# Gate columns one expert per Fourier batch, batches written out, and an early load of the second layer's weights

**Trace summary.** How to read it: one execution, slowest core, us unless ns; L and a number is a source line. 1 busy time by engine, 2 the same in 40 slices (tenths; PEclk the granted TensorE clock), 3 DMA queues, 4 the chain that set the end, 5 groups by cost and what they waited for, 6 DMA issues and landing times. The chain is left out here.

```text
span 2786.7 us, 79268 instructions
## 1 busy us (share of the span) xinstructions
PE 2592.2 (93%) x21956; PEld 2246.2 (81%) x21957; DVE 1634.3 (59%) x5417; ACT 1138.8 (41%) x2732; POOL 758.5 (27%) x715
## 2 busy tenths in 40 slices
PE   7878748999999999999999949999999999999997
PEld 4555547888888888888888838888888888888886
DVE  6877565777787877777878723333333333333332
ACT  1545553545454544454555413333333333333332
POOL 0688751222222222222222201111111111111111
PEclk9888758999999999999999979999999999999999
DMA  7454662222222222222221351111111111111110
GB/s 294 167 174 146 235 195 74 77 75 79 78 79 74 76 73 76 76 79 78 78 73 61 138 202 49 46 50 45 49 47 45 49 49 45 51 45 49 46 45 18
DMA packets 97770, 243.12 MB, mean 87 GB/s; under 512 B 17469, under 2 KB 40009, under 8 KB 90960
## 3 DMA queue, kind: packets, MB, share of 16 engines
q1 hardware_dynamic: 66400, 163.59, 18.7%
q0 software_dynamic: 29040, 75.94, 7.6%
q10 hardware_dynamic: 2176, 2.11, 0.3%
HBM read 144.14 MB, written 101.24 MB: 88 GB/s over the span
## 5 line engine op out<-in xcount | busy, mean ns | idle before, releaser
L1416 PE MATMUL m_y_ps<-wall,m_h 128*128 x9888 | 1131.9, 275 | 7.1 <-ACT m_h L1482 3.4
L1392 PE MATMUL m_h_ps<-m_xT,wall 128*128 128x256 f16 x9888 | 1117.5, 273 | 6.7 <-issue 3.4
L1416 PEld LDWEIGHTS m_y_ps<-wall,m_h 128*128 128x128 f16 x9888 | 961.4, 98 | 141.7 <-issue 12.6
L1392 PEld LDWEIGHTS m_h_ps<-m_xT,wall 128*128 x9888 | 968.6, 98 | 123.3 <-issue 7.9
L1482 ACT ACTIVATE m_h<-m_h_ps 128x512 f16<-128x512 f32 x824 | 484.6, 598 | 869.2 <-PE m_h_ps L1392 866.6
L1589 DVE SCALAR_TENSOR_TENSOR m_h<-m_h_ps,m_h 128x512 f16<-128x512 f32 x824 | 550.7, 689 | 377.4 <-ACT m_h L1482 362.1
L1765 POOL DMA_INDIRECT rows<-m_xout,m_dest x206 | 233.8, 1135 | 848.0 <-DVE m_xout L1673 814.6
L1765 POOL DMA_INDIRECT out<-m_xout,m_dest x206 | 200.3, 973 | 964.9 <-ACT m_xout L1490 931.5
L526 POOL DMA_INDIRECT rows<-rowbuf,dest x192 | 244.7, 1274 | 138.4 <-ACT rowbuf L569 89.0
L1501 ACT ACTIVATE m_sq<-m_y_ps 128x256 f32<-128x256 f32 x206 | 77.0, 379 | 358.1 <-PE m_y_ps L1416 358.1
L1490 ACT ACTIVATE m_xout<-m_y_ps,m_sc 128x256 f32<-128x256 f32 x412 | 172.2, 471 | 115.6 <-DVE m_sc L1625 104.5
(11 more groups left out here) (221 smaller groups left out, 1737.9 us busy)
## 6 DMA issues: line engine op xcount, KB each, us to landing
m_xin<-rows SPq DMA_DIRECT2D x206, 258.0 KB, 2.6
wall<-in_x_fold SPq DMA_DIRECT2D x16, 1536.0 KB, 8.0
m_wf<-in_moe_w SPq DMA_DIRECT2D x32, 512.0 KB, 5.5
w_parts<-m_wparts SPq DMA_DIRECT2D x16, 1024.0 KB, 8.8
wall<-w_parts SPq DMA_DIRECT2D x16, 1024.0 KB, 14.6
wall<-in_moe_w SPq DMA_DIRECT2D x28, 512.0 KB, 7.1
w2t<-in_w_turned SPq DMA_DIRECT2D x16, 512.0 KB, 4.3
rows<-m_xout,m_dest POOLq DMA_INDIRECT x206, 3.0
```

The lines of the kernel that those rows point to most:

```text
L1392: last = t.matmul(h_ps[:, f // 2, f % 2, :], w[:, wp, c, f * P:(f + 1) * P], xT[:, par, xp, c, :], start=(n == 0), stop=(n == 3 * KC - 1))
L1416: last = t.matmul(y_ps[:, r, 0:cols], h[:, par, hp, f, r * P:(r + 1) * P], w[:, wp, f, 0:cols], start=(n == 0), stop=(n == 3 * FC - 1))
```

**Starting point.**

| what | value |
|---|---|
| median of 3 runs | 2789.58 us |
| profiled execution, its own time | 2788.53 us |
| its span in the trace | 2786.7 us |
| PE busy | 2592.2 us (93%) |
| DVE busy | 1634.3 us (59%) |
| ACT busy | 1138.8 us (41%) |
| POOL busy | 758.5 us (27%) |
| Fourier stage, up to the first rows of the first layer | 0 to 421 us |
| first layer, up to the first rows of the second | 421 to 1638 us |
| Fourier scatters (L526), 192 of them | 244.7 us, 1274 ns each |

**Computes.**

```python
def _attn_ref(x):                       # x: 8 x 3072 x 256
    X = np.fft.fft(x, axis=1)
    X = np.fft.fft(X, axis=2)
    return X.real.astype(np.float32)

def _moe_ref(x, w_gate, w1, w2):        # w1: 8 x 256 x 1024, w2: 8 x 1024 x 256
    logits = x @ w_gate
    expert_idx = np.argmax(logits, axis=1)
    ...                                 # gate_w: softmax value of the chosen expert
        h = np.maximum(xe @ w1[e], 0.0)
        out[mask] = gate_w[mask, None] * (h @ w2[e])

def _moe2_ref(x, expert_emb, tau, w1, w2):
    xn = x / (np.linalg.norm(x, axis=-1, keepdims=True) + 1e-06)
    en = expert_emb / (np.linalg.norm(expert_emb, axis=-1, keepdims=True) + 1e-06)
    logits = xn @ en.T / tau
    ...                                 # then as above
```

**Change tried.** The turned second weights (`w2t`) have one buffer of half an expert in place of two, and each batch from the second on computes the gate columns of one expert; VectorE keeps them in a new tile `wext` and copies them to the staged weights later. The batch loops of ScalarE, VectorE and TensorE are written out. In a batch VectorE makes four folds first and routes later, and TensorE's counts stand behind unit 6. Expert 6's weights (the fourth in order of preparation) are squared and split before the last routing. In the first layer ScalarE's queue loads the second layer's parts expert by expert behind each of the last eight blocks, the second layer waits for each expert alone, every expert gets at least one block, and SyncE and ScalarE write four paddings each.

```diff
+PREP_IN = {2: 0, B - 2: 1, B - 1: 2}
...
-        w_ready = [sem(f"w_ready{l}") for l in range(2)]
+        w_ready = [sem(f"w_ready{e}") for e in range(E)]
...
-    w2t = sb("w2t", [P, 2, KC, F // 2])
+    w2t = sb("w2t", [P, KC, F // 2])
+    wext = sb("wext", [P, E, FC * E])
... SyncE, Fourier stage
+            for b in range(1, B - 1):
+                if b + 2 < B:
+                    next_x(b + 2, 0)
+                    next_x(b + 2, 1)
+                load_w2t(b - 1, 1)
+                load_w2t(b, 0)
+                if b in (1, 3):
+                    for q in range(2):
+                        load_w((b - 1) // 2, q)
...
             load_expert(2)
-            load_expert(3, turned=False)
-            for r in range(2):
-                load_w2t(3, r)
-            load_expert(4, turned=False)
-            load_expert(5, turned=False)
-            for r in range(2):
-                load_w2t(4, r)
-            load_expert(7, turned=False)
-            load_expert(6, turned=False)
-            for r in range(2):
-                load_w2t(5, r)
+            load_expert(3)
+            load_w2t(E - 2, 1)
+            load_w2t(E - 1, 0)
+            load_expert(4)
+            load_expert(5)
+            load_expert(7)
+            load_w2t(E - 1, 1)
+            load_expert(6)
             sp.wait_ge(sm["table"], 1)
             pad_rows(sp, k, rows0, sm["pad_out"])
-            for i in (6, 7):
-                for r in range(2):
-                    load_w2t(i, r)
... VectorE, a batch
-                ahead(0)
-                spectrum(b, 0)
-                ahead(1)
...
+                    for i in range(4):
+                        ahead(i)
+                    spectrum(b, 0)
+                    if b >= 2:
+                        ext_columns(b - 2)
+                    ahead(4)
+                    ahead(5)
                     largest(b - 1, opp)
+                    spectrum(b, 1)
+                    ahead(6)
                     route_first(b - 1, opp)
-                spectrum(b, 2)
-                ahead(4)
...
+                    spectrum(b, 2)
                     route_b(b - 1, T1, ids[:], opp, oob[:])
-                ahead(5)
-                ahead(6)
... VectorE, behind the batches
+            ext_columns(E - 2)
             largest(B - 1, 1)
+            weight_scales(3)
+            weight_high(3)
+            weight_low(3, 0)
             route_first(B - 1, 1)
-            weight_scales(3)
             route_b(B - 1, T1, ids[:], 1, oob[:])
+            weight_low(3, 1)
... TensorE, a batch
+                else:
+                    extend(b - 1, 0)
                 unit(b, 4)
                 unit(b, 5)
-                if prep is not None:
-                    extend(prep, 0)
-                    extend(prep, 1)
                 if first:
                     feature_0_turned()
-                else:
-                    counts(b - 1)
                 now(0)
                 unit(b, 6)
+                if not first:
+                    counts(b - 1)
                 now(2)
                 if prep is not None:
                     weight_total(prep)
                 unit(b, 7)
                 now(4)
+                if not first:
+                    extend(b - 1, 1, prep)
... block_table
-    ch.step(v.tensor_scalar(cnti[:, 0, :], cnt, float(BLK - 1), None, ALU.add))
+    ch.step(v.tensor_scalar(cnti[:, 0, :], cnt, 1.0, float(BLK - 1), ALU.max, ALU.add))
... SyncE, end of the first layer
-                sp.wait_ge(sm["w_out"], 16 * 2 * E)
-                sp.wait_ge(sm["h_done"], 4 * NB)
-                for e in range(E):
-                    load_parts(sp, k, 1, w1_parts, w2_parts, e, 0)
-                sp.wait_ge(sm["y_done"], NB)
-                for e in range(E):
-                    load_parts(sp, k, 1, w1_parts, w2_parts, e, 1)
+                sp.wait_ge(sm["table"], 1)
+                pad_rows(sp, k, rows[1], sm["pad_out_sp"], range(E // 2))
+                sp.wait_ge(sm["pad_out_sp"], 16 * (E // 2))
... ScalarE, first layer
+            def next_w1(e):
+                act.wait_ge(sm["h_done"], 4 * (NB - E + e + 1))
+                load_parts(act, k, w1_parts, w2_parts, e, 0)
+            def next_w2(e):
+                act.wait_ge(sm["y_done"], NB - E + e + 1)
+                if e == E - 1:
+                    act.wait_ge(sm["w_out"], 16 * 2 * E)
+                load_parts(act, k, w1_parts, w2_parts, e, 1)
...
-                pad_rows(act, k, rows[1], sm["pad_out"])
+                pad_rows(act, k, rows[1], sm["pad_out"], range(E // 2, E))
... TensorE, second layer
-                pe.wait_ge(w_ready[layer], 16 * 2 * E)
+            weights_in(0)
```

More of the change, by code:

```diff
@@ L214, in wait_alone, with load_parts @@
     eng.sem_inc(passed)
-def load_parts(sp, k, layer, w1_parts, w2_parts, e, q):
+def load_parts(eng, k, w1_parts, w2_parts, e, q):
     c0, src = ((0, w1_parts), (2 * KC * F, w2_parts))[q]
-    src = src[layer][e]
-    sp.dma_start(k["wall"][:, e, c0:c0 + src.shape[-1]], src).then_inc(k["w_ready"][layer], 16)
+    src = src[1][e]
+    eng.dma_start(k["wall"][:, e, c0:c0 + src.shape[-1]], src).then_inc(k["w_ready"][e], 16)
 def load_weight(sp, t, dst, q, done):
@@ L365, in fft_phase @@
         "initpool", "x_in0", "x_in1", "fold", "s_done", "ev_done", "g_done", "d_done", "ab_done",
-        *(f"w_in{q}_{p}" for q in range(2) for p in sorted(set(STAGE))), "w2t_in0", "w2t_in1", "w_sumsq", "w_all", "corr", "w_scale", "w_hi0", "w_hi1", "w_lo",
-        "ext", "ext_in", "rc", "tri_done", "exd", "exp_done", "dest_ok", "row_built", "mid_built", "mid_out", "mid_in",
+        *(f"w_in{q}_{p}" for q in range(2) for p in sorted(set(STAGE))), "w2t_in", "w_sumsq", "w_all", "corr", "w_scale", "w_hi0", "w_hi1", "w_lo",
+        "ext", "ext_in", "ext_put", "rc", "tri_done", "exd", "exp_done", "dest_ok", "row_built", "mid_built", "mid_out", "mid_in",
         "dvA", "dvB", "dvW", "zrow", "onehot", "pool_passed", "table", "table_ps", "pad_out")}
@@ L431, in load_w2t @@
             def load_w2t(i, r):
-                if i:
-                    sp.wait_ge(sm["ext"], 2 * (i - 1) + r + 1)
-                sp.dma_start(w2t[:, r].rearrange("p k f -> p (k f)"), a["w2_turned"][PREP[i], r]).then_inc(sm[f"w2t_in{r}"], 16)
+                if i or r:
+                    sp.wait_ge(sm["ext"], 2 * i + r)
+                sp.dma_start(w2t[:].rearrange("p k f -> p (k f)"), a["w2_turned"][PREP[i], r]).then_inc(sm["w2t_in"], 16)
             def next_x(b, h):
@@ L464, in _ @@
             load_w2t(0, 0)
-            load_w2t(0, 1)
-            load_w(0, 0)
-            load_w(0, 1)
             sp.wait_ge(sm["zrow"], 2)
@@ L473, in _, with load_expert @@
             next_x(2, 1)
[L474 to L486, removed]
-                    for r in range(2):
-                        load_w2t(i, r)
+            for b in range(1, B - 1):
[7 more added lines that the diff above has]
+                        load_w((b - 1) // 2, q)
+            def load_expert(i):
                 for q in range(2):
@@ L492, in _ @@
             load_expert(2)
-            load_expert(3, turned=False)
-            for r in range(2):
-                load_w2t(3, r)
-            load_expert(4, turned=False)
-            load_expert(5, turned=False)
-            for r in range(2):
-                load_w2t(4, r)
-            load_expert(7, turned=False)
-            load_expert(6, turned=False)
-            for r in range(2):
-                load_w2t(5, r)
+            load_expert(3)
[6 more added lines that the diff above has]
+            load_expert(6)
             sp.wait_ge(sm["table"], 1)
             pad_rows(sp, k, rows0, sm["pad_out"])
-            for i in (6, 7):
-                for r in range(2):
-                    load_w2t(i, r)
+            sp.wait_ge(sm["pad_out"], 16 * E)
             sp.wait_ge(sm["zero_rows"], 32)
@@ L648, in batch @@
                     w_squares(prep, 1)
+                if not prev:
+                    act.wait_ge(sm["init"], INIT_G0)
+                both_signs(b, par, 0)
                 if prev:
                     exps(b - 1)
-                else:
-                    act.wait_ge(sm["init"], INIT_G0)
-                both_signs(b, par, 0)
-                rows_1(0, 2)
                 even_n(b, 3)
                 both_signs(b, par, 2)
+                rows_1(0, 2)
+                both_signs(b, par, 4)
                 rows_1(2, 4)
-                both_signs(b, par, 4)
                 rows_1(4, 6)
@@ L664, in _ @@
             batch(0, 0, 0)
[L665 to L670, removed]
+            batch(1, 1, 1)
+            for b in range(2, B):
+                batch(b, b % 2, prep=PREP_IN.get(b))
             def old_row(c):
@@ L676, in row @@
                 build_rows(B - 1, 1, c, c + 1)
+            w_squares(3, 0)
+            w_squares(3, 1)
             both_signs(B - 1, 1, 6)
@@ L684, in _ @@
             old_row(11)
-            w_squares(3, 0)
-            w_squares(3, 1)
```

(118 more changed lines are left out.)

**After the run.** New time over old: 1.0253, so slower.

The changed kernel takes 2862.11 us (median of 4 runs, 2858.37 to 2865.35) against 2790.64 us before (4 runs, 2789.18 to 2792.86): a ratio of 1.0253, with a 95% interval of 1.0238 to 1.0269. It is slower by 71 us, where 46 us of gain were forecast.

What follows compares the result with a forecast made beforehand. It took the expert layers' matrix work to bound the kernel except in three stretches, with TensorE, VectorE and GpSimd each needing some 32 us per Fourier batch. Gains of 18 + 14 + 14 = 46 us gave 2744 us, between 2720 and 2770.

Steps and rivals of the forecast that it cites:

- the sum: Whole kernel: gains of 18 + 14 + 14 = 46 us, giving 2744 us.
- the three stretches: Fourier batches, the work behind them, and between the expert layers: not bound by matrix work; 18, 14 and 14 us gained.
- The batches: Fourier stage: TensorE's 12.34 us wait leaves the path, 4.51 us replaces it; 35 us each for six, 18 us gained.
- The tail of the Fourier stage: Behind the Fourier stage: turned-weight loads gone, last scatters still drain; about 14 of 23 us gained.
- The change of layers: Between the layers: four padding stores on each of two queues, about 8.5 us issue instead of 17.05; about 14 us gained.
- The early loads: First layer's last eight blocks: loads spread where ScalarE is half idle; should cost nothing.
- The way to the other side: Fourier stage: slowed scatters make GpSimd the pace, 43 us a batch, 30 us lost, 2806 us; slower had chance 0.05.

**Why the prediction was wrong.**

The main cause of the outcome: TensorE's loop of six blocks in the first expert layer, which the change does not touch, was pushed to another place in TensorE's program by the longer, written-out Fourier code ahead of it, and there each of its 15 jumps back stalls the engine. The first layer grew from 1187.89 to 1293.83 us. Of these 105.9 us, 63.6 us were waits put down to issue, and 41 us went with a granted clock of 0.50 (1.2 GHz) behind each stall, where one product took about 8.1 us in place of 5.40. With 96 idle instructions at the start of TensorE's program, and nothing else, the changed kernel took 2756.56 us in place of 2862.11 us. With 126 such instructions in the kernel before, that kernel took 2894.88 us in place of 2790.3 us. With the loop written out, so that there is no jump back, the changed kernel took 2753.76 us.

The step that failed is the sum itself: it added the gains of the three stretches that the diff aims at (18 us in the Fourier batches, 14 us behind them, 14 us between the layers) and took the 103 blocks of the first layer as unchanged, since no instruction of them changes on TensorE. The profile before could not show that this loop stood at a good place; but the diff did show that the code ahead of it grows, and an unstalled loop of 1649 instructions was a thing to ask about. The page "Runtime: NRT & Kernel Launch" of the Trainium skill, section "Instruction fetch mechanics", warns that a taken branch whose target is outside the current two pages waits for a fetch. The traces agree that a jump back can wait for instructions: the queue that carries them moved 169 packets of 16 KB in the changed kernel and 34 with the 96 idle instructions, so each stalled pass fetched 9 packets, (169 - 34) / 15, that a smooth pass did not. They disagree with the two pages as a rule for TensorE: the same loop, over six of that page's blocks of 256 instructions long, jumped back without a wait in the kernel before and in the changed kernel with 96 idle instructions.

Without the stalls, in the changed kernel with 96 idle instructions, the Fourier stage takes 404.56 us, the first layer 1189.06, the way to the second 15.22 and the second 1145.86: a span of 2754.7 us against 2786.7 us before, so 32.0 us gained where 46 were forecast. A second step failed there: the sum took GpSimd to need some 32 us a batch, as its busy time of 32 us in 40 said. From its first scatter to its last GpSimd was the pace of the Fourier stage in both kernels, at some 38 us a batch. Term by term (the Fourier stage is read from the changed kernel itself, where it took 403.61 us):

- The batches, 18 us forecast at 35 us each. On TensorE nearly right: from the third batch's first product to the last's, one batch took 38.1 us before (91.42 to 282.00 us, five batches) and 35.8 us after (87.72 to 266.61 us), and over six batches that makes 14.1 us. The wait for the counts over the batches fell from 44.9 to 12.3 us; waits for evictions rose from 10.6 to 28.5 us, as ScalarE waits for scatters to free the row buffers (50.0 us before, 60.1 us after). But little of this reached the end of the stage. GpSimd's table of waits from 60 to 420 us, two lines before and two after, holds one long wait for the first rows and short gaps besides:

```profile
POOL rows L526 <- ACT rowbuf L569: 89.0, 30, 75.4
POOL rows L526 <- issue: 44.2, 145, 0.3
POOL rows L516 <- ACT rowbuf L559: 83.1, 21, 74.2
POOL rows L516 <- issue: 46.1, 151, 0.3
```

  Once begun, the scatters follow each other with 0.30 to 0.32 us between them, all but two of 192 times before and all but three after. The 26 scatters of the stretch from 180 to 220 us before are busy for 32.08 us, and with 0.30 us ahead of each that is 39.9 of 40 us. All scatters ran from 88.30 to 397.21 us before, 38.6 us a batch, and from 87.29 to 390.85 us after, 37.9 us a batch. So the end of the scatters came only 6.4 us earlier, of 18 us forecast.
- The tail of the Fourier stage, 14 us forecast. From the last batch's first product to the first transposes of the layer it went from 142.0 to 137.0 us, 5.0 us gained, because the scatters reach far into it; from the end of the last scatter it went from 26.8 to 12.8 us, the 14 us of the forecast. These 14.0 and the 6.4 us above make the 20.4 us of the stage. VectorE was done with the last weight at 420.1 us before and at 390.4 us after, 30 us earlier, and so no longer ends the stage alone: the last scatter ends at 390.85 us. The next rows were requested only at 400.87 us; what fills the 10 us in between the trace does not show. The forecast took all loads of turned weights out of the tail; one is left there, for which TensorE waited 7.20 us.
- The change of layers, 14 us forecast. Right: 28.76 to 15.22 us, 13.5 us.
- The early loads cost about nothing, as forecast: the first layer took 1189.06 us with them and 1187.89 us without.
- The way to the other side that the prediction named, scatters slowed until GpSimd becomes the pace at 43 us a batch, did not happen: GpSimd was the pace already, and its scatters became no slower (240.2 us busy against 244.7). The time did end on the other side, by a way that was not on the list.

**What to carry to other kernels.**

An edit can slow a loop that it does not touch, by moving it within an engine's program: when code ahead of a long loop on the busiest engine grows or shrinks, compare the loop's period, the waits put down to issue at the first instruction of a pass, and the packets of the instruction queues, before judging the edit. The test is cheap: some idle instructions where the engine waits anyway move the loop and leave all else alone, and here told 105.6 us of place from 34 us of gain. Writing such a loop out (2753.76 us) leaves no jump back that could stall, while padding holds only until the next edit ahead of it; that it helps wherever the code stands is argued, as it was run at one place.

A busy share of 80% does not show that an engine has room: GpSimd's 32 us in 40 were a full engine with 0.30 us between its instructions. Look at the gaps before counting on the rest.

**What the runs showed of the hardware.**

- A loop of 1649 instructions on TensorE ran without a stall at two starts, and with a stall in each jump back at two others. Counted from the start of its program, as the remainder on division by 256, the loop starts at 50 (before) and 16 (changed, moved by 96) where it is smooth, and at 176 (changed, and before moved by 126) and 128 (changed, moved by 208) where it stalls. The Trainium skill, "Runtime: NRT & Kernel Launch", section "Instruction fetch mechanics", gives 2048 instructions of TensorE's memory in blocks of 256, so 8 blocks. An estimate from it: a loop of 1649 instructions touches 7 blocks or 8, by its start, and all five kernels fit if it stalls when it touches all 8 and 16 to 79 instructions that my count misses stand ahead. That this is the reason is not shown, and the border itself was not measured.
- In the three kernels without a stall the packets of queue q8 go with the length of TensorE's program: 26 packets for about 6750 instructions (before), 34 for 8790 (changed, moved by 96) and 127 for 32,660 (changed, loop written out), 257 to 260 instructions each. By that measure the 9 packets of a stalled pass are some 2300 instructions, more than the whole loop of 1649, and a smooth pass fetches none.
- A stall of one part (3.0 us a pass) cost 4.6 us a pass: the first layer took 1257.5 us, 68.4 us more than the smooth one, over 15 jumps. A stall of two parts, 4.2 us a pass, cost 7.0 us. A third to two fifths of that is beyond the standing still, and goes with the granted clock that falls behind the stall.
- VectorE's loop of the same layer, 961 instructions, has waits put down to issue in both kernels (29.2 us in 13 waits before, 25.9 us in 6 after, up to 4.6 us each). Whether its jumps back cause them no run shows. They can have cost little: VectorE is busy for 788.5 of the 1000 us from 500 to 1500 us before, and TensorE's waits for VectorE in that layer sum to 4.5 us (2.9 and 1.6).
- GpSimd issued 193 scatters in a row with at least 0.30 us between one and the next, also where the profile shows nothing that it waited for.
